# Attention and two MLPs on one core: identity products in TensorE's waits, tile loads ahead of weight loads, four splits moved

## The chip, the cores and the metric

The kernel runs on one core of a Trainium2 chip. The metric is the time of one execution on the device in microseconds (us); before the change the median of 3 runs is 627.65 us (626.48 to 628.71). The engines of the core are TensorE (PE, with its weight loads as PEld), VectorE (DVE), ScalarE (ACT), GpSimd (POOL) and SyncE (SP), which here only issues DMAs.

## The reference

Everything is float32. An attention over q, k, v of shape (2, 8, 768, 64) with 8 global keys and a causal local window of 96 keys, then two MLPs over its 1536 tokens of width 512, each with weights 512x2048 and 2048x512:

```
scores = q @ k.T / 8 + bias(head, distance)   # kept: the first 8 keys, and 0 <= i - j < 96; else -1e9
x = softmax(scores) @ v                       # to 1536 x 512
x = leaky(x @ w_in) @ w_out                   # leaky(h) = max(0.01 h, h)
h = x @ w_in2
out = ((a0 + a1 h + a2 h^2 + a3 h^3) / (1 + |b0||h| + |b1| h^2 + 1e-6)) @ w_out2
```

## The kernel before, in words

**Pairs and tiles.** The queries are cut into 12 tiles of 128 tokens; a tile has 4 pairs of heads, so there are 48 pairs, and pair j belongs to tile j // 4. A tile at the start of a batch sees 128 keys ("one half"), every other one 256 (two halves: 32 global keys and the 96 before it, and its own 128).

**Two stages of attention.** Pairs 0 to 19 (`AHEAD` = 20, tiles 0 to 4) are computed ahead of the MLPs, in an order written out by hand on every engine: step s holds on PE `early_scores(s)`, `transpose_p(s - 3)` and `early_values(s - 4)` (lines 756 to 771). For a pair, DVE takes the maximum with the distance table (`negated_scores`, line 1087), ACT the exponential (`exps`), DVE the inverse sums (line 1127), POOL scales (`scale_p`, line 510), PE transposes (line 624), DVE copies the transposes (line 1111), PE multiplies with the values (line 637), ACT copies the result x to one of two slots (`copy_early_x`, line 862) and POOL splits it into a high and a low part of reduced precision (`split_early_x`, lines 517 and 519), since the products of the MLPs are made of three products of such parts. Pairs 20 to 47 are computed inside the steps of the first MLP, one per step from step n = 3 on (pair j = n + 17).

**MLP steps.** A step n is one chunk of 128 of the 2048 hidden columns for 512 tokens: `product_in(n)` (12 matmuls, line 694), the activation on ACT and DVE, and `product_out(n - 2)` (12 matmuls, line 724). 48 steps make one MLP, 96 both. POOL splits the weights of each step in the order of its `step`: `split_w_in(n + 1)`, `split_w_out(n - 1)`, and for an attending step `split_v` and `scale_p`. The first block of 512 tokens needs x of pairs 0 to 15; pairs 16 to 19 are needed 16 steps later. Around the seam POOL's order is: splits of pairs 15 and 16, `split_w_in(1)`, step 1, splits of pairs 17 to 19, step 2 and so on.

**Loads.** SP issues nearly all of them, in one list (lines 367 to 394), and an issue that waits for a semaphore holds all behind it. Two slots each for queries with keys (`early_in`) and for values. `load_queries_and_keys(i)` waits until the scores of tile i - 2 are done (line 295), `load_values(i)` until its values products are done (line 333). A tile has 256 KB of queries, 64 + 448 KB of keys and 256 + 192 + 64 KB of values; a chunk of w_in or w_out has 256 KB. `load_raw(j)` loads queries and keys of a later pair, for pairs 20 to 23 in 8 issues each. `swap_tables` (SP too) copies the distance tables with their halves exchanged into the place of the early queries and keys.

**Start.** `ident` is made by POOL in the first 1.5 us. PE computes the scores of pairs 0 and 1 as soon as the first queries and keys are in, then waits for a flag made from the two sizes (`flag_done`), which chooses between this order and a slow general one. Only the fast one runs here.

Of the kernel before, what the change touches and what calls it, by code (L numbers as in the profile page):

```python
# [5 lines left out]
ALU = mybir.AluOpType  # L6
ACT = mybir.ActivationFunctionType
F32 = mybir.dt.float32
# [4 lines left out]
P = 128  # L13
# [9 lines left out]
def attention_mlp_mlp(nc, q, k, v, sizes, w_in1, w_out1, w_in2, w_out2, coefficients, out):  # L23
    B, KD, _, S = q.shape
# [36 lines left out]
    def o_bank(j):  # L61

        return 6 + j % 2 if j < AHEAD else 7
# [19 lines left out]
    with ExitStack() as ctx:  # L83
# [35 lines left out]
        def cut(at, *shape):  # L119
            n = 1  # L120
            for s in shape:
                n *= s
            flat = arena[:, at:at + n]
            if len(shape) == 1:
                return flat
            names = "abc"[:len(shape)]
            return flat.rearrange(f"p ({' '.join(names)}) -> p {' '.join(names)}",
                                  **{names[i]: shape[i] for i in range(len(shape) - 1)})
# [11 lines left out]
        def hidden_at(n):  # L140

            return prob[:, n].rearrange("p h c -> p (h c)") if n < 2 else h_act[:, n % 2]


        raw = cut(4608, 2, 4, P)

# [128 lines left out]
        def key_parts(j):  # L275

            return j - AHEAD + 1 + min(j - AHEAD + 1, KD)
# [8 lines left out]
        def _(sp):  # L286
# [6 lines left out]
            def load_queries_and_keys(i):  # L293
                b_, t = tile_of(i)
                sp.wait_ge(s_ready, 2 * KD * (i - 1))
                load_queries(i)
                for c0, k0, n in key_window(t):
                    sp.dma_start(k_in[:, i % 2, :, c0:c0 + n], k[b_].rearrange("g p s -> p g s")[:, :, k0:k0 + n]
                                 ).then_inc(qk_in[i % 2], 16)
# [22 lines left out]
            def swap_tables():  # L322

                sp.wait_ge(k_lo_done, key_parts(AHEAD + KD - 1))
                for part, heads in zip(swapped, (slice(0, 6), slice(6, 8))):
                    for half in range(2):
                        sp.dma_start(part[:, :, half * P:(half + 1) * P],
                                     tables[1][:, heads, (1 - half) * P:(2 - half) * P]).then_inc(swapped_in, 16)

            def load_values(i):  # L330
                b_, t = tile_of(i)
                if 2 <= i < TIL + 3:
                    sp.wait_ge(o_ready, KD * (i - 1))
                elif i >= 2:
                    sp.wait_ge(v_lo_done, KD * (i - 1) - AHEAD)
                for half, p0, k0, n in window(i):
                    sp.dma_start(v_in[p0:p0 + n, i % 2, half].rearrange("p (g c) -> p g c", g=KD),
                                 v[b_].rearrange("g s c -> s g c")[k0:k0 + n]).then_inc(v_in_s[i % 2], 16)
# [8 lines left out]
            def load_weights_out(mlp, f):  # L347
                w_out = (w_out1, w_out2)[mlp]
                sp.dma_start(w_raw[:, f, 512:1024], w_out[f * P:(f + 1) * P, :]).then_inc(w_out_s[f], 16)

            def load_weights(mlp, f):
                load_weights_in(mlp, f)
                load_weights_out(mlp, f)
# [12 lines left out]
            fast = sp.value_load(flag[0:1, 0:1], min_val=0, max_val=1)  # L366
            with sp.If(fast > 0):
                load_queries_and_keys(2)
                load_weights_out(0, 0)
                load_weights_out(0, 1)  # L370
                load_values(2)
                load_queries_and_keys(3)
                load_weights(0, 2)
                load_values(3)
                load_queries_and_keys(4)
                load_weights(0, 3)
                load_values(4)
                load_raw(AHEAD)
                load_raw(AHEAD + 1)
                load_weights(0, 4)  # L380
                load_values(TIL + 1)
                load_weights(0, 5)
                load_weights(0, 6)
                sp.wait_ge(table_done, H)
                for j in range(AHEAD + 2, PAIRS):
                    i, hp = divmod(j, KD)
                    load_raw(j)
                    f = j - AHEAD - 2 + EARLY_WEIGHTS
                    if f < NF:
                        load_weights(0, f)  # L390
                    if j == AHEAD + KD + 2:
                        swap_tables()
                    if i + 1 < NT and hp == 2:
                        load_values(i + 1)
# [37 lines left out]
        def _(pool):  # L432
# [79 lines left out]
            def split_early_x(j):  # L512

                i, hp = divmod(j, KD)
                hi = xT_hi[:, hp, i * P:(i + 1) * P]
                pool.wait_ge(x_copied, j + 1)
                pool.tensor_scalar(hi, x_all[:, j % 2], 1.0, 1.0, ALU.mult, ALU.mult).then_inc(early_x_hi, 1)
                pool.wait_ge(early_x_hi, j + 1)
                pool.tensor_tensor(xT_lo[:, hp, i * P:(i + 1) * P], x_all[:, j % 2], hi.bitcast(F32), ALU.subtract
                                   ).then_inc(early_x_done, 1)  # L520

            def make_first_tables(hp):
# [4 lines left out]
            def step(n, attend):  # L527

                j = OFFSET + n
                if 0 < n < 2 * STEPS - 1:  # L530
                    split_w_in(n + 1)
                if 0 <= n - LAG + 1 < 2 * STEPS:
                    split_w_out(n - LAG + 1)
                if late(n - LAG):
                    late_low_g(n - LAG)
                if attend and AHEAD <= j < PAIRS:
                    split_v(j)
                    scale_p(j)
# [3 lines left out]
            with pool.If(fast > 0):  # L542
                pool.wait_ge(setup, NEAR_DONE)
                for hp in range(KD):
                    make_first_tables(hp)
                for s in range(AHEAD):
                    if s >= 5:
                        split_early_x(s - 5)
                    scale_p(s)
                    if s == 2:  # L550
                        high_w_in(0)
                    if s == 3:
                        low_w_in(0)
                for j in range(AHEAD - 5, AHEAD - 3):
                    split_early_x(j)
                split_w_in(1)
                step(1, True)
                for j in range(AHEAD - 3, AHEAD):
                    split_early_x(j)
                for n in range(2, OVER):  # L560
                    step(n, True)
            with pool.Else():
                for i in range(2):
                    pool.wait_ge(qk_in[i], 16 * fills(i)[0])
                    pool.wait_ge(v_in_s[i], 16 * fills(i)[1])
                pool.wait_ge(s_ready, 4)
                pool.iota(cut(2560, S).bitcast(I32), [[-1, S]], base=0, channel_multiplier=1).then_inc(iota_done, 1)
                pool.iota(cut(3328, S).bitcast(I32), [[1, S]], base=0, channel_multiplier=0).then_inc(iota_done, 1)
                split_w_in(0)
                split_w_in(1)  # L570
                for n in range(OVER):
                    step(n, False)
# [5 lines left out]
        def _(pe):  # L578
# [151 lines left out]
            def step(n, attend):  # L730
# [15 lines left out]
                if n >= LAG:  # L746
                    product_out(n - LAG, 0)
                    product_out(n - LAG, 1)

            early_scores(0)  # L750
            early_scores(1)
            pe.wait_ge(ident_done, 2)
            pe.wait_ge(flag_done, 1)
            fast = pe.value_load(flag[0:1, 0:1], min_val=0, max_val=1)
            with pe.If(fast > 0):
                for s in range(2, AHEAD):
                    early_scores(s)
                    if s >= 3:
                        transpose_p(s - 3)
                    if s >= 4:  # L760
                        early_values(s - 4)
                transpose_p(AHEAD - 3)
                early_values(AHEAD - 4)
                transpose_p(AHEAD - 2)
                early_values(AHEAD - 3)
                product_in(0, 0, SPLIT)
                transpose_p(AHEAD - 1)
                early_values(AHEAD - 2)
                product_in(0, SPLIT)
                early_values(AHEAD - 1)  # L770
                product_in(1)
                for n in range(2, OVER):
                    step(n, True)
# [42 lines left out]
        def _(act):  # L816
# [40 lines left out]

            def copy_early_x(j):
                act.wait_ge(o_ready, j + 1)
                if j >= 2:  # L860
                    act.wait_ge(early_x_done, j - 1)
                act.activation(x_all[:, j % 2], ps[:, o_bank(j), 0:P], ACT.Copy).then_inc(x_copied, 1)

            def split_x(j):
                i, hp = divmod(j, KD)
# [529 lines left out]
```

## Time and profile before

| | us |
|---|---|
| median of 3 timed runs | 627.65 (626.48 to 628.71) |
| the profiled execution, its own time | 633.91 |
| its span in the trace | 632.1 |
| PE busy | 613.5 |
| POOL busy | 464.9 |
| DVE busy | 437.9 |
| ACT busy | 356.4 |
| first product of the first MLP begins at | 51.61 |

All times in rows are of the profiled execution, from the start of its span. The span holds a part of about 52 us in which only attention runs, and behind it the MLPs with the rest of the attention in their first half. A row's "idle before" is the time its engine stood still before it, with the engine or DMA that released it.

### The profile page before, as it was taken

The page shows a single profiled execution, that of the slowest core. Times are in us where ns is not written, and L with a number is a line of the kernel's source. Part 1 is how long each engine was busy: PE and PEld are TensorE (multiplying, and loading weights), DVE is VectorE, ACT ScalarE, POOL GpSimd, SP SyncE. Part 2 cuts the span into 40 slices and gives each one's busy share as a digit, 9 for nine tenths or more (in the row PEclk, how much of TensorE's full clock was granted, in tenths as well). Part 3 has the DMA queues.
Part 4 walks back from the last instruction along what each step waited for, and adds up shares of the span by engine and source line. Part 5 has one row for each costly group of instructions (what it writes and reads, how often), then busy time and mean ns, then how long its engine had stood idle before and what let it go on. Part 6 is the DMA issues. An engine that isn't in the chain of part 4 may idle for free.

```text
span 632.1 us, 9533 instructions
## 1 busy us (share of the span) xinstructions
PE 613.5 (97%) x2972; PEld 499.2 (79%) x2972; DVE 437.9 (69%) x968; ACT 356.4 (56%) x788; POOL 464.9 (74%) x601
## 2 busy tenths in 40 slices
PE   5989899999999999999999999999999999999996
PEld 2557788888878888878888888888888888888885
DVE  5674776676777767633222289888888888888885
ACT  5553555556656655532221277776676666777664
POOL 6678988878878788866776667766677666777672
PEclk9989999999999999999999999999999999999999
DMA  9465347531221211013322200000010000100001
GB/s 231 137 179 156 83 120 192 152 106 42 59 67 39 77 38 34 4 37 100 101 92 93 88 29 1 1 1 0 2 67 1 2 0 1 67 2 0 2 0 68
DMA packets 63321, 38.98 MB, mean 62 GB/s; under 512 B 8480, under 2 KB 57632, under 8 KB 63264
## 3 DMA queue, kind: packets, MB, share of 16 engines
q1 hardware_dynamic: 61664, 37.51, 20.5%
q10 hardware_dynamic: 1600, 0.79, 0.5%
q8 instruction: 27, 0.44, 0.3%
q14 instruction: 30, 0.25, 0.1%
HBM read 34.08 MB, written 3.15 MB: 59 GB/s over the span
## 4 chain that ended last, share of the span: by engine, by line
PE 90%; POOL 3%; DVE 3%; DMA 1%; issue 1%; ACT 1%; SPq 0%; POOLq 0%; DVEq 0%
PE ps L694 40%; PE ps L724 38%; PE ps L624 4%; PE ps L591 2%; PE ps L608 2%; PE ps L637 2%; PE ps L652 1%; PE ps L651 1%; PE ps L650 1%; DMA arena<-in_k_dram 1%; POOL wo_lo L496 1%; POOL wi_lo L484 1%; DMA counts<-in_sizes_dram 0%; POOL wo_hi L494 0%; POOL arena L510 0%
## 5 line engine op out<-in xcount | busy, mean ns | idle before, releaser
L694 PE MATMUL ps<-xT_hi,wi_lo 128*128 128x512 f32 x384 | 152.4, 397 | 0.0
L694 PE MATMUL ps<-xT_hi,wi_hi 128*128 128x512 f32 x384 | 150.0, 391 | 1.1 <-DVE g_lo L1155 1.1
L694 PE MATMUL ps<-xT_lo,wi_hi 128*128 128x512 f32 x384 | 150.2, 391 | 0.0
L484 POOL TENSOR_TENSOR wi_lo<-w_raw,wi_hi 128x512 fp32r<-128x512 f32 x96 | 124.3, 1295 | 7.9
L496 POOL TENSOR_TENSOR wo_lo<-w_raw,wo_hi 128x512 fp32r<-128x512 f32 x94 | 122.4, 1302 | 7.8
L479 POOL TENSOR_SCALAR wi_hi<-w_raw 128x512 fp32r<-128x512 f32 x96 | 59.6, 621 | 47.9 <-PE ps L694 45.3
L494 POOL TENSOR_SCALAR wo_hi<-w_raw 128x512 fp32r<-128x512 f32 x94 | 59.8, 636 | 45.2 <-PE ps L724 45.2
L1155 DVE TENSOR_TENSOR g_lo<-ps,g_hi 128x512 fp32r<-128x512 f32 x93 | 63.9, 687 | 32.9 <-ACT g_hi L923 32.6
L923 ACT ACTIVATE g_hi<-ps 128x512 fp32r<-128x512 f32 x93 | 56.0, 603 | 52.2 <-DVE ps L1147 46.0
L694 PEld LDWEIGHTS ps<-xT_hi,wi_hi 128*128 128x128 f32 x384 | 72.2, 188 | 16.0 <-issue 1.8
L694 PEld LDWEIGHTS ps<-xT_lo,wi_hi 128*128 128x128 f32 x384 | 72.1, 188 | 14.3 <-issue 0.2
L694 PEld LDWEIGHTS ps<-xT_hi,wi_lo 128*128 128x128 f32 x384 | 72.2, 188 | 12.9
L724 PE MATMUL ps<-g_hi,wo_hi 128*128 128x512 f32 x192 | 75.3, 392 | 0.3 <-DVE xT_lo L1192 0.3
L724 PE MATMUL ps<-g_lo,wo_hi 128*128 128x512 f32 x192 | 74.8, 390 | 0.0
L724 PE MATMUL ps<-g_hi,wo_lo 128*128 128x512 f32 x192 | 74.7, 389 | 0.0
L1147 DVE SCALAR_TENSOR_TENSOR ps<-ps,arena 128x512 f32<-128x512 f32 x48 | 33.0, 688 | 57.5 <-ACT arena L880 57.4
L724 PE MATMUL ps<-wo_hi,g_hi 128*128 128x512 f32 x184 | 71.7, 390 | 0.0
L724 PE MATMUL ps<-wo_hi,g_lo 128*128 128x512 f32 x184 | 71.6, 389 | 0.0
L724 PE MATMUL ps<-wo_lo,g_hi 128*128 128x512 f32 x184 | 71.6, 389 | 0.0
L510 POOL TENSOR_SCALAR arena<-arena,stats 128x256 f32<-128x256 f32 (+1 forms) x96 | 43.5, 463 | 37.9 <-DVE stats L1127 37.5
L892 ACT ACTIVATE ps<-ps 128x512 f32<-128x512 f32 x48 | 28.0, 584 | 61.4 <-PE ps L694 61.4
L880 ACT ACTIVATE arena<-ps 128x512 f32<-128x512 f32 x48 | 28.8, 600 | 58.8 <-PE ps L694 58.2
(93 smaller groups left out, 1147.6 us busy)
## 6 DMA issues: line engine op xcount, KB each, us to landing
w_raw<-in_moe_w_in_dram SPq DMA_DIRECT2D x32, 256.0 KB, 2.9
w_raw<-in_moe_w_out_dram SPq DMA_DIRECT2D x32, 256.0 KB, 3.2
arena<-in_k_dram SPq DMA_DIRECT2D x59, 64.0 KB, 2.4
arena<-in_q_dram SPq DMA_DIRECT2D x56, 64.0 KB, 2.3
arena<-in_v_dram SPq DMA_DIRECT2D x12, 256.0 KB, 4.1
out_dram<-arena SPq DMA_DIRECT2D x12, 256.0 KB, 2.3
arena<-in_v_dram SPq DMA_DIRECT2D x10, 192.0 KB, 3.5
arena<-in_k_dram SPq DMA_DIRECT2D x3, 448.0 KB, 5.6
```

The source lines that it names most:

```text
L479: pool.tensor_scalar(wi_hi[:, n % 2], w_raw[:, f, 0:512], 1.0, 1.0, ALU.mult, ALU.mult).then_inc(wi_hi_done, 1)
L484: pool.tensor_tensor(wi_lo[:, n % 2], w_raw[:, n % NF, 0:512], wi_hi[:, n % 2].bitcast(F32), ALU.subtract).then_inc(wi_lo_done, 1)
L494: pool.tensor_scalar(hi, src, 1.0, 1.0, ALU.mult, ALU.mult).then_inc(wo_hi_done, 1)
L496: pool.tensor_tensor(lo, src, hi.bitcast(F32), ALU.subtract).then_inc(wo_lo_done, 1)
L510: pool.tensor_scalar(p, p, rinv[:, c:c + 1], 1.0, ALU.mult, ALU.mult).then_inc(scaled, 1)
L694: mm = pe.matmul(dst, ws[:, n % 2, w], xs[:, kd, tok], start=i == 0, stop=i == 3 * KD - 1)
L724: mm = pe.matmul(dst, stationary, moving, start=first and i == 0, stop=last and i == 2)
L880: act.activation(hidden_at(n), h_bank(n), ACT.Copy, scale=0.01).then_inc(hs_done, 1)
L892: act.activation(work(n), h_bank(n), ACT.Abs).then_inc(y_done, 1)
L923: act.activation(g_hi[:, n % GRING], g, ACT.Copy).then_inc(g_hi_done, 1)
L1147: dve.scalar_tensor_tensor(h_bank(n), h_bank(n), 1.0, hidden_at(n), ALU.mult, ALU.max).then_inc(h_used, 1)
L1155: dve.tensor_tensor(g_lo[:, n % GRING], src, g_hi[:, n % GRING].bitcast(F32), ALU.subtract).then_inc(g_lo_done, 1)
```

## The change

Four things. PE gets a function that multiplies the identity with itself into a bank that nobody reads; it is called with 7 products ahead of the first scores, 3 after the wait for the flag and 3 in step 3. SP's list is reordered. The x of pairs 16 to 19 gets slots of its own, in the place of the keys of tile 4, so ACT's copies of them wait for no split. The splits of these pairs go into POOL's MLP steps 3 to 6, behind the scaling; the copy of the tables then waits for them.

```diff
+        def early_x(j):
+            return x_all[:, j % 2] if j < FIRST else cut(3584 + (j - FIRST) * P, P)
...
                 sp.wait_ge(k_lo_done, key_parts(AHEAD + KD - 1))
+                sp.wait_ge(early_x_done, AHEAD)
...
                 load_queries_and_keys(2)
+                load_values(2)
                 load_weights_out(0, 0)
+                load_queries_and_keys(3)
+                load_values(3)
                 load_weights_out(0, 1)
-                load_values(2)
-                load_queries_and_keys(3)
+                load_queries_and_keys(4)
+                load_values(4)
                 load_weights(0, 2)
-                load_values(3)
-                load_queries_and_keys(4)
-                load_weights(0, 3)
-                load_values(4)
                 load_raw(AHEAD)
                 load_raw(AHEAD + 1)
+                load_weights(0, 3)
                 load_weights(0, 4)
...
-                pool.tensor_scalar(hi, x_all[:, j % 2], 1.0, 1.0, ALU.mult, ALU.mult).then_inc(early_x_hi, 1)
+                pool.tensor_scalar(hi, early_x(j), 1.0, 1.0, ALU.mult, ALU.mult).then_inc(early_x_hi, 1)
...
-                for j in range(AHEAD - 5, AHEAD - 3):
-                    split_early_x(j)
+                split_early_x(FIRST - 1)
                 split_w_in(1)
-                step(1, True)
-                for j in range(AHEAD - 3, AHEAD):
-                    split_early_x(j)
-                for n in range(2, OVER):
+                for n in range(1, OVER):
                     step(n, True)
+                    if n in range(3, 3 + KD):
+                        split_early_x(FIRST + n - 3)
...
+            def keep_busy(products):
+                for _ in range(products):
+                    pe.matmul(ps[:, 7, 0:P], ident[:], ident[:], start=True, stop=True)
+
+            pe.wait_ge(ident_done, 2)
+            keep_busy(7)
             early_scores(0)
             early_scores(1)
-            pe.wait_ge(ident_done, 2)
             pe.wait_ge(flag_done, 1)
+            keep_busy(3)
             fast = pe.value_load(flag[0:1, 0:1], min_val=0, max_val=1)
             with pe.If(fast > 0):
                 for s in range(2, AHEAD):
                     early_scores(s)
+                    if s == 3:
+                        keep_busy(3)
...
-                if j >= 2:
+                if 2 <= j < FIRST:
                     act.wait_ge(early_x_done, j - 1)
-                act.activation(x_all[:, j % 2], ps[:, o_bank(j), 0:P], ACT.Copy).then_inc(x_copied, 1)
+                act.activation(early_x(j), ps[:, o_bank(j), 0:P], ACT.Copy).then_inc(x_copied, 1)
```

## Rows read from the trace of the kernel before

**Rows 1.** The page's first section: busy time, share of the span, instructions.
```profile
PE 613.5 (97%) x2972; PEld 499.2 (79%) x2972; DVE 437.9 (69%) x968; ACT 356.4 (56%) x788; POOL 464.9 (74%) x601
```
**Rows 2.** Windows: stretch, length, busy time per engine, granted clock, DMA share, GB/s.
```profile
10.00:20.00 10.00, 9.62 (x39) 4.71 (x40) 5.98 (x33) 7.66 (x31) 7.49 (x17) 1.00 0.77 199
30.00:40.00 10.00, 8.25 (x76) 5.16 (x74) 8.24 (x35) 6.28 (x25) 9.24 (x23) 1.00 0.65 186
40.00:50.00 10.00, 9.54 (x71) 6.00 (x73) 6.92 (x30) 5.13 (x20) 5.85 (x15) 0.83 0.52 118
```
**Rows 3.** Timeline of PE, 0 to 65 us: start, length, instruction, count, idle before.
```profile
4.82 1.23 PE L591 MATMUL ps<-arena 64*128 64x128 f32 x8 [4.82 <-DMA arena<-in_q_dram]
7.81 1.32 PE L591 MATMUL ps<-arena 64*128 64x128 f32 x8 [1.77 <-DVE stats L1087]
10.38 0.69 PE L624 MATMUL ps<-ident,arena 128*128 128x128 f32 x2 [1.24 <-POOL arena L510]
11.00 1.23 PE L591 MATMUL ps<-arena 64*128 64x256 f32 x4
...
21.02 1.23 PE L591 MATMUL ps<-arena 64*128 64x256 f32 x4
...
27.34 0.70 PE L591 MATMUL ps<-arena 64*128 64x256 f32 x4
...
30.96 0.70 PE L591 MATMUL ps<-arena 64*128 64x256 f32 x4
...
40.11 0.70 PE L591 MATMUL ps<-arena 64*128 64x256 f32 x4 [1.85 <-DMA arena<-in_k_dram]
...
42.84 1.23 PE L591 MATMUL ps<-arena 64*128 64x256 f32 x4
...
45.22 0.70 PE L591 MATMUL ps<-arena 64*128 64x256 f32 x4
...
51.61 0.50 PE L694 MATMUL ps<-xT_hi,wi_hi 128*128 128x512 f32 x1
...
64.49 0.39 PE L724 MATMUL ps<-g_hi,wo_lo 128*128 128x512 f32 x1
```
**Rows 4.** Waits of PE, 55 to 110 us: total, times, longest.
```profile
PE ps L608 <- issue: 1.3, 1, 1.3
PE ps L624 <- POOL arena L510: 0.3, 1, 0.3
```
**Rows 5.** Timeline of all engines, 0 to 8 us: POOL and DVE.
```profile
1.19 0.29 POOL L435 TENSOR_SCALAR_AFFINE_SELECT ident<-ident 128x128 f32<-128x128 f32 x1 [0.24 <-POOL ident L433]
...
7.16 0.29 DVE L1087 CUSTOM_DVE_ANT_0 arena<-ps,arena 128x128 f32<-128x128 f32 x1 [0.26 <-POOL arena L524]
```
**Rows 6.** Timeline of SP's queue: DMA issues, start and time to issue.
```profile
21.13 1.33 SPq L337 DMA_DIRECT2D arena<-in_v_dram  x3
...
23.05 1.06 SPq L298 DMA_DIRECT2D arena<-in_k_dram  x2
...
31.07 2.19 SPq L337 DMA_DIRECT2D arena<-in_v_dram  x3
...
39.67 0.72 SPq L315 DMA_DIRECT2D arena<-in_k_dram  x1
...
50.91 0.60 SPq L344 DMA_DIRECT2D w_raw<-in_moe_w_in_dram  x1
```
**Rows 7.** DMA issues of 23.0 to 24.1 us: KB, us to landing.
```profile
arena<-in_k_dram SPq DMA_DIRECT2D x1, 448.0 KB, 5.6
```
**Rows 8.** Timelines of ACT and POOL behind the seam.
```profile
60.90 0.28 ACT L862 ACTIVATE arena<-ps 128x128 f32<-128x128 f32 x1 [3.03 <-POOL xT_lo L519]
...
59.95 0.30 POOL L517 TENSOR_SCALAR xT_hi<-arena 128x128 fp32r<-128x128 f32 x1
...
62.40 0.62 POOL L479 TENSOR_SCALAR wi_hi<-w_raw 128x512 fp32r<-128x512 f32 x1
...
79.51 0.94 POOL L510 TENSOR_SCALAR arena<-arena,stats 128x256 f32<-128x256 f32 x2 [1.25 <-DVE stats L1127]
```

More of the change, by code:

```diff
@@ L516, in split_early_x @@
                 pool.wait_ge(x_copied, j + 1)
-                pool.tensor_scalar(hi, x_all[:, j % 2], 1.0, 1.0, ALU.mult, ALU.mult).then_inc(early_x_hi, 1)
+                pool.tensor_scalar(hi, early_x(j), 1.0, 1.0, ALU.mult, ALU.mult).then_inc(early_x_hi, 1)
                 pool.wait_ge(early_x_hi, j + 1)
-                pool.tensor_tensor(xT_lo[:, hp, i * P:(i + 1) * P], x_all[:, j % 2], hi.bitcast(F32), ALU.subtract
+                pool.tensor_tensor(xT_lo[:, hp, i * P:(i + 1) * P], early_x(j), hi.bitcast(F32), ALU.subtract
                                    ).then_inc(early_x_done, 1)
```

## The prediction

> **What bounds the kernel now.** I read the page's busy times first: TensorE (PE) is busy for 613.5 of 632.1 us [rows 1], so at most 18.6 us can go, plus what PE does at too low a clock. Next the windows, for where that is. One row misleads [rows 2]: from 10 to 20 us the granted clock reads 1.00, but the matmuls there are slow. The PE timeline shows it [rows 3]: the four matmul instructions of one pair's scores take 1.23 us at 11.00 and at 21.02, and 0.70 us from 27.34 on. The same 0.70 runs at 40.11, and in 40 to 50 us, where the granted clock is 0.83, the form is back at 1.23 (42.84) and at 0.70 again at 45.22. So until about 27 us TensorE runs at the lower of its two levels (1.2 GHz), though it has worked without a gap since 10.38; then at 2.4 GHz; it waits 1.85 us for keys at 40.11, falls, and is back by 45.22.
>
> Up to 51.61, where the first MLP product starts, the kernel is the attention of pairs 0 to 19, written out step by step (step s: scores of pair s, transposes of s-3, values of s-4). Behind that PE is nearly solid: the waits of PE from 55 to 110 us hold only 1.3 us and 0.3 us [rows 4]. There are therefore three places to win: the low clock before 27 us, the wait for keys with the fall behind it, and 1.6 us around 68 to 73 us.
>
> **Part 1, the identity products.** Thirteen products of 128x128 are added. The trace has none; bounds: below, the first four score products (64x128) take 1.23 us together, 0.31 us each [rows 3]; above, a transpose of this size is one instruction of 0.31 us (two take 0.62 us up to 11.00, from 10.38 to 11.00), and a plain product has two instructions, so 0.62 us. Seven take 2.2 to 4.3 us from about 1.5 us (identity ready [rows 5]) and end at 3.7 to 5.8; PE waits for the first queries until 4.82 anyway. Three fill 1.77 us of waiting before 7.81, three the 1.24 us before 10.38. The work that hides them is the chain DVE, ACT, POOL that releases the first transpose at 10.38; DVE takes the first scores only at 7.16, where a distance table from POOL, not the scores, released it [rows 5]. I take 0.5 us a product at the low level: 3.5, 1.5 and 1.5 us, which fits but for some tenths, cost 0. With 0.62 us everywhere the three blocks overrun and push the first transpose to about 12.1: 1.8 us.
>
> What they may bring is the clock. In the present trace PE is idle for most of the time before 10.38 and rises 17 us later; with them it has worked almost unbroken since 1.5 us. I take it that the level is 2.4 GHz from about 10 us on. The Trainium skill, "TensorE: Matmul & The Clock Gate", section "What's actually happening", says that the clock is released by activity, at a moment that varies between executions of one kernel. The trace agrees on the first (rise after long work, fall after a wait); one profile can't show the second.
>
> Step length at the high level: 27.34 to 30.96 is two steps, 1.81 us each. POOL was busy 9.24 and DVE 8.24 of 10 us there [rows 2], so nothing goes much below 1.81, though the early steps hold less PE work. Scores of pair 4: 10.7 instead of 11.00. Pair 8: 10.7 + 4 x 1.81 = 17.9 instead of 21.02. Pair 12 by compute: 25.2 instead of 30.96.
>
> **Part 2, the order of loads.** Now the supply decides. SP's queue is in order. Values of tile 2 wait for the values products of tile 0, that is the end of step 7, and went out at 21.13, at once when step 8 began [rows 6]; queries and keys of tile 3 stand behind them. Its last, 448 KB, was issued at 23.6 (second of the two at 23.05) and landed 5.6 us later [rows 7]: 29.2, 8.1 us after the trigger. The chain for tile 4 began at 31.07 and its keys released the scores at 40.11: 9.0 us. Each chain carries 1280 KB. The change puts one w_out chunk (256 KB) into each of these chains, between values and queries. Price: at least its issue, about 0.5 us; at most its share of bytes, 256/1280 x 8.1 = 1.6 us; I take 1.0, in the middle. Moving the 512 KB of weights(0, 2) behind tile 4 relieves its chain by something between 0 and 1 us (the two chains differ by 0.9 us, and only the second had them before it); I take 0, since they were issued right after the keys of tile 3 and had 6 us to land.
>
> Tile 3: trigger 17.9, landing 17.9 + 8.1 + 1.0 = 27.0, against 25.2 by compute. So step 12 starts at 27.0. Tile 4: trigger at the end of step 11, 25.2, landing 25.2 + 9.0 + 1.0 = 35.2, against 27.0 + 4 x 1.81 = 34.2. Step 16 starts at 35.2 instead of 40.11. What is late next is thus the keys again.
>
> From step 16 to the first MLP product it took 51.61 - 40.11 = 11.5 us. Two steps in it, 40.11 to 45.22, took 5.11 instead of 3.62 us: the fall cost 1.5 us. The wait of 1.8 us at step 12 is as long as the one that made it fall. If it falls there, step 16 comes at 27.0 + 7.2 + 1.5 = 35.7, 0.5 us later than the keys. I count that 0.5, and no fall behind step 16, where the wait is at most 1 us. The first MLP product: 35.7 + 10.0 = 45.7 instead of 51.6, a gain of 5.9 us.
>
> SP's other moves: weights(0, 3) goes behind the 16 raw loads, which took from 39.67 to 50.91 [rows 6]. Now: values of tile 4 at about 34, weights(0, 2) after it, raw loads to 48, weights(0, 3) issued until 49 and landed by 54 (5.6 us as the keys). Their product is the fourth, which started after 64.49 [rows 3], 13 us behind 51.61, so now about 58.7; its split takes about 2 us on POOL. Slack 2.7 us: cost 0; without that cover each us of lateness costs one. The new wait of the table swap for the early splits stands in step 9 or so of the second loop, long after them; only raw loads are behind it: 0.
>
> **Part 3, the splits of pairs 16 to 19.** POOL did three of them in one block, 59.95 to 62.40 [rows 8], 0.82 us each, ahead of the split that the fourth product waits for, and a fourth (pair 16) earlier, ahead of the split for the second product. ACT stood 3.03 us at its copy for pair 19 until such a split gave the slot back (60.90), with the second hidden-layer activation behind it; DVE follows ACT, and its low half of the queries came so late that PE waited 1.32 us for the scores of pair 20 (the releaser in rows 4 is "issue", but line 598 waits for that half). With own slots ACT waits for none, and POOL is 4 x 0.82 = 3.3 us ahead. Both waits of rows 4 should go: 1.6 us. The splits return in steps 3 to 6, one each: POOL sat idle 1.25 us before the scaling at 79.51 [rows 8], more than 0.82 us. Cost 0; if that gap were gone, up to 4 x 0.8 = 3.3 us, for transposes follow the scaling directly.
>
> **Sum.** 5.9 + 1.6 = 7.5 us. Against the profiled execution (633.91 us, span 632.1) that gives 626.4; that one is 6.3 us above the median of the timed runs, and nothing shows where. The parts gained are waits and clock, which the timed runs may have less of, but they would then supply the new kernel faster too. I keep the difference: 627.65 - 7.5 = 620.15.
>
> **Rivals.**
> A. The keys are not late: the chains land inside four steps. Then step 16 is at 10.7 + 12 x 1.81 = 32.4, the MLP at 42.4, gain 9.2 + 1.6 = 10.8: 616.9. Against it: 8.1 and 9.0 us, both longer than 7.2. The Trainium skill, "DMA: Bandwidth & Descriptors", section "Anatomy of one DMA", fits about 2.0 us plus bytes over 436 GB/s for its measured path: 5.0 us for 1280 KB would be this rival. The trace does not agree, 8.1 us. Chance 0.10.
> B. The clock does not rise early, or falls in the gaps between steps. For it: PE worked unbroken from 10.38 and still rose only at 27. Then the attention stays as it is, the w_out chunk delays tile 4 by 0 to 1.0, and part 3 brings 1.6: gain 0.6 to 1.6, some more if it rises in between; 626.5. Chance 0.18.
> C. The slower side: the products outlast their gaps (0.62 us each) and the clock still does not rise. 1.8 + 1.0 - 1.6 = 1.2 us slower, 628.9; without part 3's gain 2.8 us, 630.5. It decides from about 0.5 us a product on. Chance 0.08.
> D. The forecast with part 3 worth nothing, since PE then meets POOL or a late weight: 5.9 us, 621.8. Chance 0.09.
> The forecast itself: 0.55.
>
> **Numbers.** What can be told from no change is 0.3%, 1.9 us: 625.8 to 629.5. Faster: forecast, A, D and a third of B, 0.80. Same: the rest of B and half of C, 0.15. Slower: 0.05. The likeliest one's own range is 618 to 622.5 (w_out chunk at 0.5 or 1.6 us, a fall or none). The range for 8 in 10 takes in A's end and most of B: 617 to 626.6.
>
> **What would show it.** Steps right: scores of pairs 4 to 8 in 0.70 us; step 8 near 18, step 12 near 27 behind a wait for keys, the first MLP product at 45 to 46; no wait of PE at the scores of pair 20; four splits on POOL one by one between scalings, with no PE wait behind. Wrong: scores at 1.23 us beyond 11 us (B); step 12 without a wait (A); the first transpose later than 10.8 (C); a PE wait for a weight split in the fourth or fifth product (D).

## The result, and the profile after

Timed 20 times each, the kernel before takes 628.77 us (626.48 to 631.37) and the changed one 625.18 us (623.77 to 628.78); the ratio is 0.9948, 95% interval 0.9932 to 0.9964. By the ratio the change is worth 3.3 us (3.6 between the medians), clear of noise, and less than half of the 7.5 us forecast. The time itself, forecast at 620.15, is missed by 5.0 us; 1.1 us of that is the start, since the median of 3 executions that the forecast took was 1.1 below that of 20. The profiled executions tell another story: the span went from 632.1 to 625.0 us, by 7.1 us. Both are true, and the difference between them is the main lesson of this case.

| | before | after |
|---|---|---|
| median of 20 timed runs | 628.77 | 625.18 |
| profiled execution, its own time | 633.91 | 627.10 |
| the same, above the median of the timed runs | 5.1 | 1.9 |
| its span | 632.1 | 625.0 |
| first MLP product begins (the seam) | 51.61 | 45.92 |
| from the seam to the transposes of pair 24 | 50.54 | 50.96 |
| from there to the end of the span | 529.9 | 528.1 |

The timeline of PE in the changed kernel, to be read against [rows 3]; columns are start, length, instruction, count, and in brackets the idle time before it with its releaser. Line numbers are three higher than before: L594 scores, L627 transposes, L756 the identity products.

```profile
1.54 3.36 PE L756 MATMUL ps<-ident 128*128 128x128 f32 x14 [1.54 <-POOL ident L440]
4.83 1.23 PE L594 MATMUL ps<-arena 64*128 64x128 f32 x8
5.98 1.38 PE L756 MATMUL ps<-ident 128*128 128x128 f32 x6
7.84 1.02 PE L594 MATMUL ps<-arena 64*128 64x128 f32 x8 [0.48 <-DVE stats L1099]
8.79 0.94 PE L756 MATMUL ps<-ident 128*128 128x128 f32 x6
10.41 0.44 PE L627 MATMUL ps<-ident,arena 128*128 128x128 f32 x2 [0.68 <-POOL arena L515]
10.77 0.70 PE L594 MATMUL ps<-arena 64*128 64x256 f32 x4
...
17.83 0.70 PE L594 MATMUL ps<-arena 64*128 64x256 f32 x4
...
27.29 1.13 PE L594 MATMUL ps<-arena 64*128 64x256 f32 x4 [2.02 <-DMA arena<-in_k_dram]
...
36.04 0.70 PE L594 MATMUL ps<-arena 64*128 64x256 f32 x4
...
45.92 0.50 PE L697 MATMUL ps<-xT_hi,wi_hi 128*128 128x512 f32 x1
```

The seven products take 3.36 us, 0.48 each, and fill the wait for the first queries. Scores take 0.70 us from 10.77 on, where they took 1.23 before. At 27.29 PE has stood still for 2.02 us and runs at the lower level for a few instructions (1.13 us), as behind 40.11 in [rows 3]. Pair 16 no longer waits for keys.

SP's queue in the changed kernel, against [rows 6]: the chain of tile 3 starts at 17.94 with the values and releases the scores at 27.29, after 9.35 us, with a w_out chunk (L354) inside.

```profile
17.94 1.33 SPq L342 DMA_DIRECT2D arena<-in_v_dram  x3
19.31 0.51 SPq L354 DMA_DIRECT2D w_raw<-in_moe_w_out_dram  x1
19.86 0.43 SPq L294 DMA_DIRECT2D arena<-in_q_dram  x1
20.34 1.06 SPq L302 DMA_DIRECT2D arena<-in_k_dram  x2
```

Behind the seam two waits of PE have become three. The wait at the scores of pair 20 (L611) is 0.91 instead of 1.32 us [rows 4], the one at its transposes is gone, and the transposes of pairs 21 and 22 wait, which they did not before:

```profile
62.83 0.71 PE L611 MATMUL ps<-k_stack,q_stack 128*128 128x256 f32 x4 [0.91 <-issue]
...
74.67 0.66 PE L627 MATMUL ps<-ident,arena 128*128 128x128 f32 x4 [0.57 <-POOL arena L515]
...
82.59 0.66 PE L627 MATMUL ps<-ident,arena 128*128 128x128 f32 x4 [0.56 <-POOL arena L515]
```

They stand 7.92 us apart, against 7.37 before. DVE and POOL there, from the timelines of the changed kernel:

```profile
71.87 0.42 DVE L1108 TENSOR_TENSOR k_stack<-arena,k_stack 64x256 fp32r<-64x256 f32 x1
72.22 0.97 DVE L1111 TENSOR_TENSOR k_stack<-arena,k_stack 64x256 fp32r<-64x256 f32 x1
...
72.08 0.82 POOL L473 TENSOR_TENSOR v_lo<-arena,v_hi 128x256 fp32r<-128x256 f32 x1
```

DVE's second low half of the keys, 0.42 us when POOL is idle, takes 0.97 us: it ends 0.3 us after v_lo does, as if it had stood until POOL was through. The inverse sums are behind it on DVE, POOL's scaling behind those, the transposes behind the scaling. The split that was put behind the scaling put 0.82 us of work into POOL's idle 1.25 us [rows 8], and by that moved v_lo onto DVE's instruction. The Trainium skill, "SBUF — State Buffer", section "Who interferes with whom", says that a DVE instruction with two inputs in SBUF contends with a GpSimd instruction that reads SBUF, through a shared read interface, and that the shared ports are an exclusive lock, so that the order of issue decides which of the two is blocked. The trace agrees: v_lo began first and took 0.82 us, DVE's instruction 0.97 instead of 0.42.

The remaining 1.8 us between the spans lie behind pair 24, where the forecast had nothing. Two places hold them. One is the first product behind the `If` that holds the hand-written order (step 32, line 811 before): PE waits 1.06 us there before and 0.21 after. The other is the last store of the output, which lands 3.1 us after its issue before and 2.2 us after. Rows of PE's timelines and of the DMA queues (kind: packets, MB, share; and the store's KB and us to landing), each time first before, then after:

```profile
272.42 0.47 PE L694 MATMUL ps<-xT_hi,wi_hi 128*128 128x512 f32 x1 [1.06 <-DVE g_lo L1155]
266.20 0.47 PE L697 MATMUL ps<-xT_hi,wi_hi 128*128 128x512 f32 x1 [0.21 <-DVE g_lo L1167]
```

```profile
q8 instruction: 2, 0.03, 7.4%
...
q8 instruction: 1, 0.02, 3.0%
```

```profile
out_dram<-arena SPq DMA_DIRECT2D x1, 256.0 KB, 3.1
...
out_dram<-arena SPq DMA_DIRECT2D x1, 256.0 KB, 2.2
```

The middle rows are of 267.96 to 270.96 us before and 262.63 to 265.63 after, both ahead of that product. The queues of the kind "instruction" run beside both places in all 14 traces of this case: where two packets of q8 stand ahead of the product, PE waits 1.06, 1.29 or 1.32 us (before, before_again, splits_only), where there is one, at most 0.21; where a packet of q14 falls into the last store (before, before_again, loads_only, products_only), it takes 2.7 to 3.1 us, and in the ten others 2.1 to 2.2. That code came late to PE, and that its loading held up the store, is a guess from this; no run varied it.

### The profile page after: what moved, and what is told of

The parts are those of the page before. It is cut to its first block, busy times and chain, and to the rows that moved or that the text cites. A ratio compares the mean times of both kernels' runs of the same rounds, so it can differ in the third digit from the quotient of the medians.

```text
span 625.0 us, 9581 instructions
## 1 busy us (share of the span) xinstructions
PE 611.5 (98%) x2998; PEld 500.2 (80%) x2998; DVE 442.0 (71%) x968; ACT 357.2 (57%) x788; POOL 465.4 (74%) x601
## 4 chain that ended last, share of the span: by engine, by line
PE 91%; DVE 4%; DMA 2%; issue 1%; ACT 1%; POOL 1%; SPq 0%; DVEq 0%
PE ps L697 41%; PE ps L727 39%; PE ps L627 3%; PE ps L611 2%; PE ps L640 1%; PE ps L594 1%; DMA arena<-in_k_dram 1%; PE ps L655 1%; PE ps L653 1%; PE ps L654 1%; DVE arena L1099 1%; DMA counts<-in_sizes_dram 1%; POOL arena L515 0%; DVE k_stack L1111 0%; DVE arena L1188 0%
```

## The experiments

Theory 1: the change's gain is the early clock alone; the profile of before caught an execution whose clock rose late, so its seam (51.61) overstates what there is to win; the moved splits cost more than they bring. The main rival: the gain needs the order of loads and the splits as well, and the gap between profile and timed runs is the profile's own cost. Each ratio is against the kernel before run on the same chip beside it, whose medians were 628.77 to 629.88 us; it is worked out from all executions of the session and so is not the quotient of two medians of the table.

| kernel | timed median, us | ratio (95% interval) | seam in its profile | seam to pair 24 |
|---|---|---|---|---|
| before | 628.77 | 1 | 51.61 | 50.54 |
| before_again | 629.24 | 1.0001 (0.9976 to 1.0025) | 45.44 | 50.54 |
| loads_only | 629.13 | 0.9998 (0.9973 to 1.0022) | 51.33 | 50.53 |
| splits_only | 628.44 | 0.9991 (0.9968 to 1.0014) | 45.79 | 50.88 |
| no_products | 628.66 | 0.9990 (0.9965 to 1.0014) | 48.26 | 50.87 |
| products_only | 624.39 | 0.9928 (0.9907 to 0.9950) | 49.07 | 50.49 |
| the change | 625.18 | 0.9948 (0.9932 to 0.9964) | 45.92 | 50.96 |
| old_loads | 624.97 | 0.9948 (0.9917 to 0.9980) | 43.93 | 50.88 |
| free_chains | 625.30 | 0.9947 (0.9922 to 0.9972) | 42.77 | 51.41 |
| later_splits | 625.89 | 0.9939 (0.9917 to 0.9961) | 45.76 | 49.79 |
| hold_clock | 624.68 | 0.9927 (0.9902 to 0.9952) | 43.52 | 50.85 |
| hold_later | 624.19 | 0.9905 (0.9887 to 0.9923) | 44.49 | 49.79 |
| early_q | 623.28 | 0.9890 (0.9870 to 0.9910) | 44.52 | 48.99 |
| best | 624.66 | 0.9907 (0.9890 to 0.9924) | 48.35 | 49.81 |

The last column is the start of the transposes of pair 24 less the seam, both from PE's timeline. Between kernels with the same code behind the seam it differs by about 0.1 us at most, free_chains apart (its wait at the scores of pair 20 was 1.39 us); the seam itself moves by 6 us in one and the same kernel.

**before_again.** No edit.

> The kernel before once more, for a second profile. Theory 1 (the moment of the first rise of the clock differs between executions, and the first profile was a late one): scores return to 0.70 us earlier than at 27 us, and the span is 626 to 630 us. Rival (the rise is always near 27 us, and the profile as such costs 5 us): rise at 27 us again, span near 632.

```profile
13.49 1.23 PE L591 MATMUL ps<-arena 64*128 64x256 f32 x4
15.39 0.70 PE L591 MATMUL ps<-arena 64*128 64x256 f32 x4
```

Two rows of PE's timeline: the same scores (L591), at the low level at 13.49 and at the high one from 15.39 on, 12 us sooner than in [rows 3], in the same kernel. Its waits for keys are 0.86 and 1.09 us, without a fall, where the first profile had 1.85 and a fall. Seam at 45.44, as early as in the changed kernel's profile; span 625.9. All of the 6.2 us between the two profiled executions of this one kernel lie ahead of the seam: behind it they take 580.5 and 580.4 us. The rival of a cost of profiling falls.

**products_only.** The 13 products put into the kernel before, and nothing else:

```diff
+            pe.wait_ge(ident_done, 2)
+            keep_busy(7)
             early_scores(0)
             early_scores(1)
-            pe.wait_ge(ident_done, 2)
             pe.wait_ge(flag_done, 1)
+            keep_busy(3)
...
+                    if s == 3:
+                        keep_busy(3)
```

> The kernel before with the 13 identity products alone. Theory 1 (the early clock is what is won): scores of pairs 4 to 8 in 0.70 us each in the profile, the first MLP product near 46 to 48 us instead of 51.61, and timed 2.5 to 4 us faster than before, nearly the whole gain of the change (ratio 0.994 to 0.996). Rival (the order of loads is needed for it, since the keys come too late otherwise): the steps are short but the wait at step 12 and 16 grows, the first product near 49 to 51, timed within 1.5 us of before.

Timed it is 0.7% faster than before, 4.5 us, at least the whole gain of the change. Six of its seven executions lie between 623.99 and 624.77 us. The seventh, 629.77, is the profiled one, and it shows how the products can fail:

```profile
4.89 0.72 PE L591 MATMUL ps<-arena 64*128 64x128 f32 x8
5.54 0.94 PE L753 MATMUL ps<-ident 128*128 128x128 f32 x6
7.93 1.32 PE L591 MATMUL ps<-arena 64*128 64x128 f32 x8 [1.46 <-DVE stats L1096]
9.18 1.65 PE L753 MATMUL ps<-ident 128*128 128x128 f32 x6
...
21.21 1.03 PE L591 MATMUL ps<-arena 64*128 64x256 f32 x4
```

The clock is at the high level as early as 4.89, so the next three products take 0.94 instead of 1.4 us and no longer fill their wait: PE stands for 1.46 us, falls to the low level (1.32 us for the scores at 7.93), and stays there until about 22 us. At pair 14 (30.47) it waits 1.63 us for keys and falls again. The seam expected for this profile, 46 to 48, was missed for these reasons (49.07); the timed gain exceeded the 2.5 to 4 us of theory 1. Not all of the gain need be the clock: this profile has no wait at the product behind the `If`, which before had 1.06 and 1.29 us.

**loads_only, no_products.** The kernel before with the new order of loads; and the changed kernel with the three `keep_busy` calls taken out.

```diff
                 load_queries_and_keys(2)
+                load_values(2)
                 load_weights_out(0, 0)
-                load_weights_out(0, 1)
...
```

```diff
-            keep_busy(7)
...
-            keep_busy(3)
...
-                    if s == 3:
-                        keep_busy(3)
```

> The kernel before with the new order of loads alone. Theory 1 (with the clock rising late the keys of tile 3 are in time and the chunk in tile 4's chain costs what the weights of tile 2 there cost before): same as before within 0.3%, ratio 0.998 to 1.002; profile: wait for keys at step 12 or 16 of 0.5 to 2 us. Rival (the order is a gain of its own): 1.5 us faster or more.

> The changed kernel without the 13 identity products. Theory 1 (the products are the whole gain): timed at the kernel before's time or up to 1 us slower than it (ratio 0.999 to 1.002), the clock rising between 15 and 27 us in the profile. Rival (loads and splits bring part of it): 1 to 2 us faster than before, ratio 0.997 to 0.998.

Neither can be told from before. The 1.5 us that the rival asked of the order of loads alone lie near the edge of its interval (up to 1.7 us faster), and the interval of loads and splits together (0.9965 to 1.0014) still holds the 1 to 2 us of its rival; but neither comes near the 4.5 us of the products alone. Both profiles are also without the wait behind the `If`, and the timed runs show no gain from that either.

**splits_only.** The kernel before with own slots for the x of pairs 16 to 19 and their splits in steps 3 to 6.

```diff
-                for j in range(AHEAD - 5, AHEAD - 3):
-                    split_early_x(j)
+                split_early_x(FIRST - 1)
...
+                    if n in range(3, 3 + KD):
+                        split_early_x(FIRST + n - 3)
```

> The kernel before with own slots and the four splits in steps 3 to 6 alone. Theory 1 (the splits lengthen DVE's low half of the keys, so that the scaling and the transposes of pairs 21 to 23 come later): the transposes of pairs 20 to 24 stand 7.9 us apart instead of 7.37 in the profile, DVE's second low-key instruction of a step takes 0.97 instead of 0.42 us, and timed it is 0 to 1 us slower than before. Rival (it brings the 1.6 us forecast, and the change lost it elsewhere): 1 to 2 us faster, steps of 7.37 us.

```profile
62.62 0.71 PE L611 MATMUL ps<-k_stack,q_stack 128*128 128x256 f32 x4 [0.84 <-issue]
66.54 0.66 PE L627 MATMUL ps<-ident,arena 128*128 128x128 f32 x4
...
74.44 0.66 PE L627 MATMUL ps<-ident,arena 128*128 128x128 f32 x4 [0.57 <-POOL arena L515]
...
82.36 0.66 PE L627 MATMUL ps<-ident,arena 128*128 128x128 f32 x4 [0.57 <-POOL arena L515]
```

PE's timeline again. From the seam to the first of these transposes it gains 0.7 us (66.54 - 45.79 = 20.75, before 73.13 - 51.61 = 21.52), and the two waits take 1.1 back: 0.34 us worse by pair 24. Its last store lands 0.7 us sooner than in before_again (2.1 against 2.8 us), so that the whole stretch behind the seam is 0.3 us shorter (580.1 against 580.4). The timed ratio can't tell it from before, 0.9991.

**later_splits.** The splits where a one-half tile is attended to, and `swap_tables` later in SP's list, since it waits for them:

```diff
-                    if n in range(3, 3 + KD):
-                        split_early_x(FIRST + n - 3)
+                    if n in range(7, 7 + KD):
+                        split_early_x(FIRST + n - 7)
...
-                    if j == AHEAD + KD + 2:
+                    if j == AHEAD + KD + 6:
                         swap_tables()
```

> The changed kernel with the four splits in steps 7 to 10, where a tile of one half is attended to and POOL and DVE have less work, and the copy of the tables four places later in SP's list. Theory 1: steps 4 to 6 are back at 7.37 us in the profile, no wait of PE at the transposes, and timed 1 to 2 us faster than the changed kernel (ratio to before 0.991 to 0.993). Rival (the steps are long for another reason, as the loads that come late): still 7.9 us between transposes, the same time as the changed kernel.

```profile
71.64 0.42 DVE L1108 TENSOR_TENSOR k_stack<-arena,k_stack 64x256 fp32r<-64x256 f32 x1
71.99 0.42 DVE L1111 TENSOR_TENSOR k_stack<-arena,k_stack 64x256 fp32r<-64x256 f32 x1
```

DVE's instruction is back at 0.42 us, the transposes stand 7.37 us apart, the waits are gone and pair 24 comes 1.17 us sooner after the seam than in the changed kernel (49.79 against 50.96). The ratios (0.9939, 0.9948) lie in each other's intervals: 1.2 us is below what so many runs resolve, and the 0.991 to 0.993 expected was not reached.

**old_loads.** The changed kernel with SP's old list.

```diff
                 load_queries_and_keys(2)
-                load_values(2)
                 load_weights_out(0, 0)
+                load_weights_out(0, 1)
+                load_values(2)
...
```

> The changed kernel with SP's list as before: products and moved splits, old order of loads. Theory 1 (the w_out chunk in tile 3's chain lengthens PE's wait at step 12 from 0.9 to 2.0 us, and the longer wait makes the clock fall, while the weights between the chains cost about as much at tile 4 in the old order): the chain from the values of tile 2 to the scores of pair 12 takes 8.2 instead of 9.35 us, timed the same as the changed kernel or up to 1.5 us faster. Rival (the new order is needed once the steps are short): waits at steps 12 and 16 both of 1 to 2 us, timed 1 to 3 us slower than the changed kernel.

**free_chains.** The changed kernel with the w_out chunks behind the values of tile 4:

```diff
                 load_values(2)
-                load_weights_out(0, 0)
                 load_queries_and_keys(3)
                 load_values(3)
-                load_weights_out(0, 1)
                 load_queries_and_keys(4)
                 load_values(4)
+                load_weights_out(0, 0)
+                load_weights_out(0, 1)
```

> The changed kernel with both w_out chunks issued behind the values of tile 4, so that nothing stands in the chains of tiles 3 and 4. Theory 1: the chain to the scores of pair 12 takes 8.2 instead of 9.35 us, the wait there is 0.9 us and the clock mostly does not fall: first MLP product at 43.5 to 44.5 instead of 45.9, timed 1 to 2.5 us faster than the changed kernel (ratio to before 0.991 to 0.993). Rival (the chains are set by start and landing of the transfers, not by the bytes before them): 9.3 us again, same time.

One row of PE's timeline of each, old_loads and then free_chains: the scores of pair 12.

```profile
26.82 0.70 PE L594 MATMUL ps<-arena 64*128 64x256 f32 x4 [1.33 <-DMA arena<-in_k_dram]
```

```profile
25.66 0.70 PE L594 MATMUL ps<-arena 64*128 64x256 f32 x4 [0.35 <-DMA arena<-in_k_dram]
```

With nothing in the chain it takes 7.7 us in free_chains (17.99 to 25.66) and 8.6 us in old_loads (18.19 to 26.82, where the issues of the values alone took 2.05 instead of 1.33 us), with one chunk 9.35. So 256 KB cost 0.7 to 1.7 us, by which of the two one compares with; my bounds were 0.5 to 1.6. In neither did the clock fall, after waits of 0.35 and 1.33 us, and neither waited at pair 16. Yet timed both equal the changed kernel, a miss for free_chains, where 1 to 2.5 us were expected. Their timed executions spread widely: half of free_chains' twelve between 623.4 and 624.2 us, the other six between 626.4 and 628.8. The seams of these two profiles are from good executions. So the order of loads moved no median here; that single falls of the clock hide its gain is a reading that these two profiles do not show.

**hold_clock.** Six more products in the wait before the scores of pair 12, into a bank that is free there. The added wait stands ahead of pairs 8 and 16 too, with no products; `early_scores` begins with the same one (line 591), so it changes nothing there:

```diff
                 for s in range(2, AHEAD):
+                    if s in (8, 12, 16):
+                        pe.wait_ge(max_done, 2 * (s - 1))
+                        keep_busy({8: 0, 12: 6, 16: 0}[s], 0)
                     early_scores(s)
```

> The changed kernel with 6 more identity products in front of the scores of pair 12, where PE waits 2 us for keys. Theory 1 (it is PE's standing still that makes the clock fall): scores of pairs 12 to 14 in 0.70 us in the profile, first MLP product 1 to 1.5 us sooner (44.4 to 45), timed 0.5 to 1.5 us faster than the changed kernel, above all its slower executions of 626.7 to 628.8 us gone. Rival (the clock falls for another reason, or the products only delay the scores): 1.1 us scores again, the same or slower.

```profile
24.88 1.60 PE L756 MATMUL ps<-ident 128*128 128x128 f32 x12
26.41 0.70 PE L594 MATMUL ps<-arena 64*128 64x256 f32 x4
```

PE's timeline: the products take 1.60 us, the keys are there by then, and no score from 10.8 us on is slow. All seven executions lie between 624.14 and 624.91 us, where 8 of the changed kernel's 20 are above 626.5. The median falls by 0.5 us only, as the better executions did not gain. With hold_later and early_q, which keep these six products, 19 timed executions end at 625.34 us at most; of the 51 of the changed kernel, old_loads, free_chains and later_splits, 18 are above 626.5. (An early fall as in products_only is still possible: hold_later's profile has one, at 8.03 us, with the clock back by 13.0.)

**hold_later, early_q, best.** hold_later is hold_clock with the splits in steps 7 to 10. early_q adds to hold_later one thing, the queries of pair 20 right behind its keys, on DVE as shown and on ACT alike with `high_q`:

```diff
-                if attend and AHEAD <= j < PAIRS:
+                if attend and AHEAD < j < PAIRS:
                     low_q(j)
...
                     low_k(j + 1)
+                    if j + 1 == AHEAD:
+                        low_q(AHEAD)
```

> The changed kernel with 6 more identity products ahead of the scores of pair 12 and the four splits in steps 7 to 10. Theory 1 (the two losses are separate and add): first MLP product near 43.5 us, transposes of pairs 20 to 24 7.37 us apart, timed 1 us faster than with the 6 products alone: about 623.5, ratio to before 0.990 to 0.992, no execution above 626. Rival (POOL's late splits only move the wait on): 624.7 again.

hold_later reached the 7.37 us between transposes and ratio 0.9905; its six executions end at 625.34 us. The median, 624.19, is above the 623.5 expected.

> The kernel of hold_later with the high and low half of pair 20's queries made one step earlier, right behind its keys. Theory 1 (PE's wait at the scores of pair 20 is a chain from the end of the third product over ACT and DVE, leaky, high and low g, then the queries, and never hung on the copies of x): the 0.85 us wait there goes, product_out of step 1 starts 0.9 us sooner after the first product, timed 0.5 to 1 us faster. Rival (POOL or the raw loads are the late part): the wait stays at 0.8 to 1.3 us.

Rows of the timelines of early_q, DVE's first and then two of PE's:

```profile
57.90 1.40 DVE L1120 TENSOR_TENSOR q_stack<-arena,q_stack 128x256 fp32r<-128x256 f32 x1
...
60.35 0.64 PE L611 MATMUL ps<-k_stack,q_stack 128*128 128x256 f32 x4
...
64.48 0.66 PE L627 MATMUL ps<-ident,arena 128*128 128x128 f32 x4 [0.29 <-POOL arena L515]
```

DVE has the queries at 59.3 and PE's scores start without a wait; 0.3 us comes back at the transposes. Pair 24 follows the seam by 48.99, 0.8 us sooner than in hold_later. At 623.28 us and a ratio of 0.9890 early_q is the fastest, and its interval (0.9870 to 0.9910) lies wholly below that of the change (0.9932 to 0.9964): it beats both the kernel before and the changed one. Against hold_later the intervals overlap (0.9887 to 0.9923): the 0.8 us are shown by the traces, not by the timed runs.

The kernel called best is the changed one with free chains, 3 products ahead of pair 12, 2 ahead of pair 16, and the later splits.

```diff
+                    if s in (8, 12, 16):
+                        pe.wait_ge(max_done, 2 * (s - 1))
+                        keep_busy({8: 0, 12: 3, 16: 2}[s], 0)
```

> The changed kernel with both w_out chunks behind the values of tile 4, 3 identity products ahead of the scores of pair 12 and 2 ahead of pair 16, and the splits in steps 7 to 10. Theory 1: first MLP product at 42.8 to 43.2 us, timed 622.5 to 623.3, ratio 0.989 to 0.991. Rival (with fewer products in the wait the clock falls in some executions): median near 623.5 with single executions of 626 to 628 as in the kernel with free chains.

It was not the best: 624.66 us where 622.5 to 623.3 was expected, and its profiled execution (628.33 us) fell back, with the seam at 48.35. Windows of it, columns as in [rows 2], the granted clock third from the end:

```profile
10.00:20.00 10.00, 9.51 (x39) 4.61 (x40) 6.34 (x33) 7.78 (x31) 7.56 (x18) 0.53 0.64 148
```

The scores were fast at 7.92, PE waited 0.44 us before them and 0.69 us before the first transposes, and from there to about 24 us it ran at the low level. The changed kernel has the same two waits (0.48 and 0.68 us) and did not fall. So the products make an early rise likely; they don't ensure it, and which wait makes the clock fall could not be told from its length in these runs.

## Why the prediction was wrong

**What held, in the profiled execution of the changed kernel.** 0.5 us a product (0.48); pair 4 at 10.7 (10.77), pair 8 at 17.9 (17.83), pair 12 at 27.0 behind a wait for keys of 1.8 (27.29, 2.02) and a fall after it, pair 16 near 35.7 (36.04), the seam at 45.7 (45.92). At pair 16 I had the keys at 35.2 and, with the fall counted, compute at 35.7; compute it was, as PE does not wait there.

**The term that was mis-sized: the 5.9 us up to the seam.** It was a difference to one execution's 51.61. The profiles of kernels without the products have their seams at 51.61, 45.44, 45.79, 48.26 and 51.33, mean 48.5; the two with the change's products and loads (the change, later_splits) at 45.92 and 45.76, mean 45.8. By these few the term is 2.7 us, not 5.9. An estimate from the timed runs agrees. Two executions of the kernel before differ only ahead of the seam, so the 5.1 and 1.9 us by which the two profiled executions lie above their medians can be taken off their seams: 51.6 - 5.1 = 46.5 and 45.9 - 1.9 = 44.0, 2.5 us apart. Timed, products_only gained 4.5 us (interval 3.1 to 5.9).

I had seen that the profiled execution was 6.3 us above the median and wrote that the timed runs would supply the new kernel faster too, so that the difference could be kept. That step failed. What sets the executions apart is when the clock rises and whether it falls at a wait for keys, and a kernel that rises early anyway has nothing to gain from being made to. The sentence "with them it has worked almost unbroken since 1.5 us" also passed over that products which run at the high level are too short for their gaps (products_only). The Trainium skill, "TensorE: Matmul & The Clock Gate", section "What's actually happening", which I cited for the rise differing between executions, was the warning. The traces agree that it differs: it comes at about 15, 20, 25 and 27 us in kernels whose PE has the same instructions up to there, and at 15 and 27 us in one and the same kernel. I had given it 0.18 as a rival of the new kernel and never applied it to the old one.

**Part 3, +1.6 us, was wrong in sign up to pair 24.** Of the two waits of [rows 4] the second went and the first only shrank: I had read PE's wait at pair 20 as hanging on ACT's 3.03 us at the copy of x [rows 8]. With ACT's wait gone PE's was still 0.91 us. DVE's timeline in the changed kernel has the low queries end at 62.73, 0.1 us before PE's scores:

```profile
61.35 1.38 DVE L1115 TENSOR_TENSOR q_stack<-arena,q_stack 128x256 fp32r<-128x256 f32 x1
```

early_q shows what they hung on: the order of DVE's work, where they stand behind leaky and low g. And the cost of the splits in steps 3 to 6, put at 0 because POOL's 1.25 us of idle time hold 0.82 us of work, was 1.1 us: the idle time was what kept v_lo clear of DVE. Net 0.3 to 0.4 us lost by pair 24 instead of 1.6 won; splits_only and later_splits agree to 0.1 us on each part in the traces.

**The w_out chunks** were priced at 1.0 us in the chain; measured 0.7 to 1.7, and the whole chain 9.35 us against the 9.1 forecast. This term was not what failed.

By terms, as an estimate for the median execution: 2.5 us up to the seam (forecast 5.9), -0.4 from there to pair 24 (forecast 1.6), and 1.8 behind it (forecast 0), together 3.9, less 0.3 by which the profiled executions' own times differ less than their spans; measured 3.6 between the medians. Without the 1.8 us, which I had not forecast, the miss would have been larger. They are known from one or two profiles of a kernel each, and whether every timed execution has them is open. Rival D (part 3 worth nothing) came nearest to what happened behind the seam. Rival B's fall of the clock in a gap took place in three of the nine profiles of kernels with the products, until after 20 us in products_only and best and until about 12 us in hold_later. Neither named the baseline. What stays open is why a clock that rose early falls in some executions and not in others with the same waits, and what the two places behind pair 24 hang on.

## What to carry to other kernels

A profile is one execution: where the timed runs are several us away from it, find out what differs (a second profile of the same kernel did it here) before sizing a gain from its stages. Idle time of an engine may be what keeps it off a port that another needs; before filling it, look at what runs beside the instructions that will shift. Padding work that is to keep TensorE's clock up must fill its gaps at both levels, since it gets shorter as soon as it works.

## What the runs showed of the hardware

The moment at which TensorE's clock rises under the same instructions varied from 15 to 27 us between executions of the same opening (five profiles without the products). Of the nine profiles with them six ran the scores at 10.8 to 11.0 us in 0.70 us and went on so up to their waits for keys; hold_later did from 13.0 on, products_only and best from 23 to 24 on. It was seen to fall after waits of 1.39 (hold_later, before the scores at 8.03), 1.46 and 1.63 (products_only), 1.76 (later_splits), 1.82 (loads_only), 1.85 (before) and 2.02 us (the change), and once, in the kernel called best, after two waits of only 0.44 and 0.69 us; it held through 1.33 (old_loads) and 1.41 us (free_chains, before the scores at 7.90). The granted clock of the first windows is no guide: it reads 1.00 between 10 and 20 us in [rows 2], where the scores take 1.23 us, and 0.53 for the same stretch of best, where they take 1.23 as well. The last store of 256 KB took 2.1 to 2.2 us from issue to landing in ten traces and 2.7 to 3.1 in the four where a packet of an instruction queue fell into it.
